# A decayed-attention and two-layer kernel: half-masks on two engine paths, a state scan that reads PSUM, reordered matrix groups and moved loads

## The diff under test

- The scores' blocks are kept in another order (`BLOCKS_OF`): the first eight are the chunks 0 to 3 of both heads, the last four the chunks 4 and 5. VectorE masks the first eight (1024 elements of a row in place of 1536). ScalarE copies the last four to SBUF, and GpSimd zeroes their upper triangles there with `affine_select`.
- ScalarE's copy `feed` of the added states is gone. TensorE writes them with the chunk innermost, and VectorE's scan reads them from PSUM.
- TensorE transposes five chunks of k in place of six, and its groups stand in another order: the scores are made in three parts, and the sum from states (`bring`) is split from `inside` and follows later. GpSimd scales q at the end of the step before.
- A bound on large decays is tested too (`cap`), from the scans' ends for most pairs.
- The first decays come from an array that is padded by the host, in two queues, ahead of the memsets; the first q go through ScalarE's queue. Rows of decays are 832 words apart in DRAM. VectorE takes over some memsets.
- The late token weights have four places in `out_rows` in place of two, and four of them are asked for in the first tile of the mixing without waiting for its product. `spare` moves from tile 2 to tile 4. `theta(0, 1)` moves into the tail of the pairs.

```diff
@@ pair_step
+        if o >= 0:
+            do.select(o)
         if p >= 0:
-            do.scale_q(p)
             do.back(p)
             do.by_token(p)
         if o >= 0:
             do.inside(o, 0)
-            do.keep(o, 0)
+        if p >= 0:
+            do.score(p, 0)
         do.scan_after(i)
         do.scale_k(i)
         do.spread(i)
+        if i < JUDGED_AT:
+            do.cap(i)
         if p >= 0:
             do.added(p)
+        if o >= 0:
+            do.bring(o, 0)
+            do.keep(o, 0)
         if piece is not None:
             do.high(piece)
-        if p >= 0:
-            do.feed(p)
...
         do.scan_before(i)
+        do.scale_q(i)
         if piece is not None:
             do.low(piece)
         do.refill(i)
         if p >= 0:
-            do.score(p)
-            if i == JUDGED_AT:
-                do.judge()
+            do.score(p, 1)
             do.mask(p)
             do.scan_state(p)
         if o >= 0:
             do.inside(o, 1)
+        if p >= 0:
+            do.score(p, 2)
+            do.mask_late(p)
+        if i == JUDGED_AT:
+            do.judge()
+        if o >= 0:
+            do.bring(o, 1)
             do.keep(o, 1)
@@ mix_batch
-            tile(do.theta, b, s + 1, last)
+            if not (isinstance(b, int) and b == 0 and s == 0):
+                tile(do.theta, b, s + 1, last)
...
-            if s == 2 and not last:
+            if s == 4 and not last:
                 do.spare(b)
@@ SyncE
         def load_weight(s):
-            if s == 0:
-                mixed.done(sp, 0)
-            for n in range(ATTENTION_PIECES + 2 * s, min(ATTENTION_PIECES + 2 * s + 2, len(pieces))):
+            for n in {0: range(7, 11), 2: range(11, 13), 3: range(13, 14)}.get(s, ()):
                 refill_piece(n)
...
+        sp.dma_start(a_in[0][half_of(0), :], a_first[half_of(0), :]).then_inc(got_a[0].sem, 16)
+        sp.wait_ge(pads, 1)
+        rows(k_in, k_rows, got_k, 0)
@@ GpSimd
+        def select(p):
+            late_copied.done(pool, p)
+            late = scores[p % 2][:, EARLY:, :]
+            pool.affine_select(out=late, in_=late, compare_op=ALU.is_ge, fill=0.0, base=0,
+                               pattern=[[0, len(BLOCKS_OF) - EARLY], [1, CHUNK]], channel_multiplier=-1).then_inc(selected.sem, 1)
@@ ScalarE
-        def feed(p):
-            kv_made.done(act, p)
-            stated.done(act, p - 2)
-            act.activation(state_in[p % 2][:, :, 0:ENTERED], added_state.rearrange("p (c e) -> p e c", e=HEAD_DIM),
-                           ACT.Copy).then_inc(state_fed.sem, 1)
+        def mask_late(p):
+            scored_late.done(act, p)
+            act.activation(scores[p % 2][:, EARLY:, :], weighed[:, EARLY:, :], ACT.Copy).then_inc(late_copied.sem, 1)
@@ VectorE
-            dve.tensor_tensor(scores[p % 2][:, :, :, :], weighed[:, :, :, :],
+            dve.tensor_tensor(scores[p % 2][:, 0:EARLY, :], weighed[:, 0:EARLY, :],
...
-                                   state_in[p % 2][:, :, :].rearrange("p e c -> p (e c)"),
+            dve.tensor_tensor_scan(state[p % 2][:, :, :].rearrange("p e c -> p (e c)"), added_state,
@@ TensorE
-                    ins = pe.matmul(added_state[half_of(g), c * HEAD_DIM:(c + 1) * HEAD_DIM], k_tokens[p % 2][:, c, half_of(g)],
-                                    v_in[p % 3][:, c, g, :], start=True, stop=True)
+                    ins = pe.matmul(added_state[half_of(g), :].rearrange("p (e c) -> p e c", c=CHUNKS)[:, :, c],
+                                    k_tokens[p % 2][:, c, half_of(g)], v_in[p % 3][:, c, g, :], start=True, stop=True)
```

More of the change, by code:

```diff
@@ L57 @@
 ENTERED = CHUNKS - 1
-LEAST = 0.625
+ROW = 832
+BLOCKS_OF = [(g, c) for g in range(2) for c in range(4)] + [(g, c) for g in range(2) for c in range(4, CHUNKS)]
+EARLY = 8
+LEAST, MOST, LARGEST = 0.625, 1.375, 1e5
 JUDGED_AT = PAIRS - 2
@@ L202, in nothing @@
     pass
-PLACES = """refill_piece scale_q back by_token inside keep scan_after scale_k spread added high feed compare scan_before low
-refill judge score mask scan_state decide store halve hold turn theta angle sines product round_z load load_first
-load_weight spare prepare mix sums end join front gate split back_ff fetch""".split()
+PLACES = """refill_piece back select by_token inside bring keep scan_after scale_k spread cap added high compare scan_before
+scale_q low refill score mask mask_late scan_state judge decide store halve hold turn theta angle sines product round_z load
+load_first load_weight spare prepare mix sums end join front gate split back_ff fetch""".split()
 Work = namedtuple("Work", PLACES, defaults=[nothing] * len(PLACES))
@@ L219, in piece_of, with compared_in @@
         return n if i % 2 == 0 and 0 <= n < ATTENTION_PIECES else None
+    def compared_in(i):
+        return [n for n in range(PAIRS) if n - (n > 1) - (n > 8) == i]
     def pair_step(i):
@@ L234, in pair_step @@
         do.spread(i)
+        if i < JUDGED_AT:
+            do.cap(i)
         if p >= 0:
             do.added(p)
+        if o >= 0:
+            do.bring(o, 0)
+            do.keep(o, 0)
         if piece is not None:
             do.high(piece)
-        if p >= 0:
-            do.feed(p)
-        for n in range(0 if i == 0 else i + 2, min(i + 3, PAIRS)):
+        for n in compared_in(i):
             do.compare(n)
+        if i in (JUDGED_AT - 1, JUDGED_AT):
+            do.cap(i + 1)
         do.scan_before(i)
+        do.scale_q(i)
         if piece is not None:
@@ L264, in pair_tail @@
         do.halve(0, 0)
-        do.scale_q(p)
         do.back(p)
+        do.select(o)
         do.by_token(p)
+        do.inside(o, 0)
         do.turn(0, 0)
@@ L280, in pair_tail @@
         do.inside(o, 1)
+        do.score(p, 2)
+        do.mask_late(p)
+        do.select(p)
+        do.bring(o, 1)
         do.keep(o, 1)
         do.store(o)
-        do.product(0, 0)
         do.halve(0, 1)
+        do.inside(p, 0)
         do.turn(0, 1)
         do.hold(0, 1)
+        do.product(0, 0)
+        do.bring(p, 0)
+        do.keep(p, 0)
         do.round_z(0, 0)
-        for half in range(2):
-            do.inside(p, half)
-            do.keep(p, half)
+        do.theta(0, 1)
+        do.inside(p, 1)
+        do.bring(p, 1)
+        do.keep(p, 1)
         do.store(p)
@@ L399, in layer @@
     x_rows = ring("x_rows", 2, [P, SEQ])
-    unused, quarter, least = (sb(x, [P, 1]) for x in ("unused", "quarter", "least"))
+    unused, quarter, least, most = (sb(x, [P, 1]) for x in ("unused", "quarter", "least", "most"))
     in_range, x_batch = (sb(x, [1, 1], mybir.dt.int32) for x in ("in_range", "x_batch"))
@@ L423, in layer @@
         resets = ps("resets", [P, 1024], part)
-        weighed = ps("weighed", [P, 2, CHUNKS, CHUNK], part)
+        weighed = ps("weighed", [P, len(BLOCKS_OF), CHUNK], part)
         turned = ps("turned", [P, 1024], part)
@@ L445, in layer @@
     spent = out_rows[:, :, :].rearrange("p f n -> p (f n)")
-    late_raw = [spent[:, u * FF_TILES // 2 * MODEL:][:, 0:MODEL_TILES * MODEL] for u in range(2)]
+    late_raw = [spent[:, u * SEQ:] for u in range(4)]
     SLOTS = [(part, hl) for part in range(2) for hl in range(2)]
@@ L473, in raw_of @@
     def raw_of(n):
-        ring_of = [t[:, :] for t in raw] if n < ATTENTION_PIECES else late_raw
-        return pieces[n].raw_of(ring_of[n % 2])
+        late = n - ATTENTION_PIECES
+        return pieces[n].raw_of(raw[n % 2][:, :] if late < 0 else late_raw[late % 4])
     def count(name, per=1):
@@ L492, in layer @@
     got_v = [count(f"got_v{u}", 16) for u in range(3)]
-    got_piece = [count(f"got_piece{u}", 16) for u in range(2)]
+    got_piece, got_late = ([count(f"got_{x}{u}", 16) for u in range(m)] for x, m in (("piece", 2), ("late", 4)))
     x_stored = [count(f"x_stored{u}", 32) for u in range(2)]
@@ L534, in layer, with late_pieces @@
     LAST, LAST_TILE, LAST_PAIR = BATCH - 1, BATCH * TOKEN_TILES - 1, PAIRS - 1
+    def late_pieces(s):
+        return range(ATTENTION_PIECES + 2 * s - 2, min(ATTENTION_PIECES + 2 * s, len(pieces))) if s else ()
     def is_last(b):
@@ L580, in refill @@
                 rows(q_in, q_rows, got_q, i + 1)
+            if i + 3 < PAIRS:
+                if i == 0:
+                    sp.wait_ge(later_pads, 2)
+                before_done.done(sp, i - 1)
+                measured.done(sp, i - 1)
+                rows(a_in, a_rows, got_a, i + 3)
+            if i + 1 < PAIRS:
+                load_v(i + 1)
             if i + 2 < PAIRS:
@@ L676, in back_ff @@
             sp.dma_start(y[b, half_tokens(half), :].rearrange("(a p) n -> p a n", p=P), y_out[half]).then_inc(stored[half].sem, 16)
+        sp.dma_start(a_in[0][half_of(0), :], a_first[half_of(0), :]).then_inc(got_a[0].sem, 16)
+        sp.wait_ge(pads, 1)
+        rows(k_in, k_rows, got_k, 0)
+        sp.wait_ge(pads, 3)
+        rows(a_in, a_rows, got_a, 1)
+        load_v(0)
+        sp.wait_ge(pads, 4)
+        rows(k_in, k_rows, got_k, 1)
+        sp.wait_ge(later_pads, 1)
```

(100 more changed lines are left out.)

115 lines of the change are left out of this document (61 added, 54 removed).

## The computation

```python
def _attn_ref(q, k, v, alpha):          # (4, 8, 768, 48) each, alpha in 0.8 .. 1.0
    for t in range(S):
        state = alpha[:, :, t, :, None] * state + einsum('bhd,bhe->bhde', k[:, :, t], v[:, :, t])
        y[:, :, t] = einsum('bhd,bhde->bhe', q[:, :, t], state)

def _moe_ref(x, w_theta, w_tok_r, w_tok_i, w_ch):   # x (4, 768, 384)
    theta = x @ w_theta
    y = einsum('ts,bsd->btd', w_tok_r, x * cos(theta)) + einsum('ts,bsd->btd', w_tok_i, x * sin(theta))
    u = x + y
    return u + maximum(u @ w_ch, 0.0)

def _moe2_ref(x, w_in, conv_w, w_out):              # d_ff 1024, 3 taps along the tokens
    h = maximum(x @ w_in, 0.0)
    gate = 1.0 / (1.0 + exp(-conv(h, conv_w)))
    return (h * gate) @ w_out

def reference(...):                     # the three in a row, the heads side by side as x
```

## The kernel as it stood

| | |
|---|---|
| median of 3 runs | 592.48 us (590.08 to 593.4) |
| the profiled execution | 589.34 us, span 587.2 us |
| PE busy | 547.8 us, 93% |
| DVE busy | 437.3 us, 74% |
| ACT busy | 269.1 us, 46% |
| POOL busy | 223.8 us, 38% |
| moved by DMA | 52.17 MB |

### One profiled run, no edit

One profiled execution on the slowest core, in us unless ns is written; L12 is line 12 of the kernel. 1 busy time (PEld: TensorE's weight loads), 2 busy tenths in 40 slices (PEclk: granted clock), 3 DMA queues, 4 the chain that ended last, 5 costly groups with the idle time before them and its releaser, 6 DMA issues.

```text
span 587.2 us, 11601 instructions
## 1 busy us (share of the span) xinstructions
PE 547.8 (93%) x4026; PEld 525.2 (89%) x4026; DVE 437.3 (74%) x658; ACT 269.1 (46%) x571; POOL 223.8 (38%) x194
## 2 busy tenths in 40 slices
PE   1899999899948999999999999999999999999996
PEld 0778777679948999999999998999999999999996
DVE  6699999855365846484648463889989899898984
ACT  3556555544333443334333454254554545545443
POOL 7466566512644124112321247023333333233332
PEclk9999999999969999999999999999999999999999
DMA  8999998512312210021002501120220202011011
GB/s 192 231 261 248 269 260 220 148 43 80 107 64 68 95 64 15 27 94 56 20 27 84 187 1 41 41 81 2 81 80 1 80 0 80 29 52 40 1 42 41
DMA packets 33914, 52.17 MB, mean 89 GB/s; under 512 B 3536, under 2 KB 23760, under 8 KB 33872
## 3 DMA queue, kind: packets, MB, share of 16 engines
q1 hardware_dynamic: 31472, 48.08, 28.6%
q10 hardware_dynamic: 2400, 3.54, 1.6%
HBM read 37.45 MB, written 14.16 MB: 88 GB/s over the span
## 4 chain that ended last, share of the span: by engine, by line
PE 68%; issue 19%; POOL 9%; DVE 2%; DMA 1%; ACT 1%; DVEq 0%; POOLq 0%; SPq 0%; ACTq 0%
PE y_bank L1174 19%; PE y_bank L1232 14%; PE x_bank L1220 7%; PE theta_bank L1220 6%; PE theta_bank L1163 5%; PE y_bank L1203 5%; PE weighed L1135 3%; PE x_sum L1101 3%; PE x_sum L1109 3%; POOL z L757 3%; POOL rest_w L719 2%; POOL z L737 2%; PE turned L1090 2%; PE turned L1118 1%; PE x_bank L1152 1%
## 5 line engine op out<-in xcount | busy, mean ns | idle before, releaser
L757 POOL TENSOR_TENSOR z<-x_tokens,z 128x384 fp32r<-128x384 f32 x64 | 68.5, 1070 | 147.8 <-ACT z L901 130.7
L1232 PE MATMUL y_bank<-first_w,z 128*128 128x384 f32 x576 | 112.2, 339 | 2.7 <-POOL z L757 2.7
L737 POOL TENSOR_TENSOR z<-z_full,z 128x384 fp32r<-128x384 f32 x48 | 48.8, 1037 | 161.5 <-ACT z L848 161.5
L1232 PEld LDWEIGHTS y_bank<-first_w,z 128*128 128x128 f32 x576 | 102.2, 188 | 3.6 <-POOL z L757 2.3
L1174 PE MATMUL y_bank<-rest_w,z 128*128 128x384 f32 x432 | 79.8, 343 | 3.1 <-POOL z L737 3.1
L1059 DVE SCALAR_TENSOR_TENSOR z_full<-out_rows,taps,x_rows 128x384 f32<-128x384 f32 x64 | 79.3, 1240 | 2.3
L1174 PEld LDWEIGHTS y_bank<-rest_w,z 128*128 128x128 f32 x432 | 76.5, 190 | 4.2 <-POOL z L737 2.2
L1174 PE MATMUL y_bank<-first_w,z 128*128 128x384 f32 x432 | 79.2, 341 | 0.0
L1174 PEld LDWEIGHTS y_bank<-first_w,z 128*128 128x128 f32 x432 | 75.7, 188 | 0.0
L1163 PE MATMUL theta_bank<-theta_w,x_t 128*128 128x384 f32 x216 | 43.7, 348 | 9.5 <-DVE x_t L975 9.5
L1163 PEld LDWEIGHTS theta_bank<-theta_w,x_t 128*128 128x128 f32 x216 | 39.4, 193 | 10.2 <-DVE x_t L975 10.0
(11 more groups left out here) (106 smaller groups left out, 1011.0 us busy)
## 6 DMA issues: line engine op xcount, KB each, us to landing
a_in<-in_a_rows SPq DMA_DIRECT2D x32, 146.2 KB, 4.4
k_in<-in_k_rows SPq DMA_DIRECT2D x32, 144.0 KB, 3.9
q_in<-in_q_rows SPq DMA_DIRECT2D x32, 144.0 KB, 4.3
v_in<-in_v_tokens SPq DMA_DIRECT2D x16, 288.0 KB, 4.4
x_scratch<-x_rows SPq DMA_DIRECT2D x32, 144.0 KB, 3.6
x_in<-x_scratch SPq DMA_DIRECT2D x24, 192.0 KB, 2.6
y<-x_all SPq DMA_DIRECT2D x7, 576.0 KB, 3.2
u_scratch<-u_sum ACTq DMA_DIRECT2D x6, 576.0 KB, 3.7
```

Of the source, the lines that this page charges most:

```text
L737: pool.tensor_tensor(z[s % 2][part][1][:, :], z_full[part][:, :], z[s % 2][part][0][:, :].bitcast(F32), ALU.subtract).then_inc(z_low.sem, 1)
L757: pool.tensor_tensor(g[k % 4][1][:, :], gated[k % 2], g[k % 4][0][:, :].bitcast(F32), ALU.subtract).then_inc(g_low.sem, 1)
L1232: ins = pe.matmul(out_bank[half][t][:, 0:MODEL], g[k % 4][gp][:, t * P:(t + 1) * P], out_w[wp][f], start=f == 0 and i == 0, stop=f == FF_T ...
```

## Expected

The prediction took TensorE, with VectorE close behind, to set the pace in the pairs, and a late w_in slice to stall batch 0's mixing; 4 + 1.5 + 1 + 10 = 16.5 us takes 592.5 to 576 us, range 567 to 584 us.

## On the chip

Change in run time: -2.7%.

The changed kernel takes 575.11 us (median of 4 runs, 574.74 to 576.85) beside 591.35 us before (4 runs, 590.08 to 593.4): a ratio of 0.9728, 95% interval 0.9689 to 0.9767, 16.2 us less.

The account below looks back on a forecast made before the run.

Parts of the forecast that it names:

- The main term: Mixing of batch 0: about 10 of 12.5 us come back once VectorE no longer stands still for the w_in slice.
- The term of the pairs: Pairs, where TensorE sets the pace: 0.3 us a step over 14 steps, 4 us saved.
- two causes: Mixing of batch 0: late weights asked for ahead and the slice two tiles later together bring back about 10 us.
- 0.14 us for one transpose less: Pairs, TensorE: one transpose in six dropped saves 0.14 us a step.
- 0.16 us for filled gaps: Pairs, TensorE: the new order fills about half of 0.96 us idle in three steps, 0.16 us a step.
- VectorE's relief: Pairs: the smaller mask takes about 0.58 us a step from VectorE, which only ends its share in the pace.
- The strongest way to a slower kernel: Pairs: GpSimd and DMA take the pace, 1.2 us more in each of 14 steps, ending at 596 us; slower 0.03.
- DMA, named as what may hold back a part of the gain: Pairs: DMA, already at a share of 1.02 with 258 GB/s, may hold back part of the 4 us.
- 1.5 us from an earlier first scan: Start: ScalarE waits 7.1 us for the first scan; padded decays in two queues should save 1.5 us.
- 1 us from the tail: Tail of the pairs: its reordering may give 1 us.

## Afterwards

### Why the prediction was right, and what it had wrong

I had forecast 576 us, from 4 us in the pairs, 1.5 us at the start, 1 us in the tail of the pairs and 10 us in the mixing of batch 0; the change took 575.1 us. The main term was right. The term of the pairs had the wrong sign. By the traces the parts are 3.3 us lost in the pairs, 3.8 us gained at the start and in the tail together, 10.6 us in the mixing of batch 0 and 2.6 us behind it. That 4 + 1.5 + 1 + 10 = 16.5 us lies within 0.3 us of the measured 16.2 us is luck: an error of 7.3 us in the pairs was made up by gains that the sum did not hold, and by 2.4 us between the medians and the traces.

- **The main cause of the gain is the place of one load in a queue.** The kernel before asked for a third of w_in in tile 2 of the mixing, in SyncE's queue behind late weights that wait for GpSimd's splits. VectorE, whose program has the high part of that slice ahead of the next tile's work, stood still for 10.4 us, TensorE then waited 7.7 us, and the granted clock fell to 0.88 and 0.82. The prediction put 10 us on it. Moving this step alone from tile 2 to tile 4 takes the kernel before from 590.4 to 582.8 us, and putting it back in the changed kernel costs 8.3 us against a like kernel on the same chip (583.9 beside 575.6 us), with a stop of VectorE of 8.1 us. In the traces the mixing of batch 0 falls from 59.9 to 49.3 us.
- **The prediction named two causes for it; only one shows.** It had the slice come late, and the late weights be asked for ahead. With the late weights asked for as before, and the slice in tile 4, the kernel takes 575.6 us beside 575.1 us, and the mixing of batch 0 49.3 us in both; with the late weights ahead and the slice in tile 2 it takes 583.9 us.
- **The pairs became slower, not faster.** The prediction took 0.14 us for one transpose less and 0.16 us for filled gaps from each step, 4 us in all. Both terms came about (0.80 to 0.70 us for the transposes, 0.28 us of gaps gone), but the step grew from 6.54 to 6.82 us: eleven steps cost 3.3 us more. The step of the prediction that failed was that the new order of the groups only fills gaps: it took the time of the scores as unchanged, since their 24 instructions are, and they went from 1.54 to 2.37 us. A matmul of the scores uses 64 of the 128 rows, a block of scores is two of them, and a block of head 0 next to one of head 1 costs together what one costs alone: two pairs (8 instructions) and two lone blocks (4 instructions) both take 0.64 us. The kernel before issued six pairs. The change puts the last four blocks into one PSUM bank and issues those of each head apart from the other's. Estimated from the groups of the traces, a group costs 0.19 us and then 0.225 us a pair or a lone block: two more groups are 0.38 us, four lone blocks for two pairs 0.45 us, together 0.83 us a step, which is what 1.54 to 2.37 us shows. Gaps (0.28 us), transposes (0.10 us) and sums (0.19 us) give 0.57 us of it back; the rest is the 0.28 us a step, within rounding. With the blocks paired again across banks, in two groups, the scores take 1.73 us, the step 6.41 us, and the kernel 570.4 us.
- The Trainium skill, TensorE: Matmul & The Clock Gate, section "The mechanism", has matmuls of different row groups overlap in the array. By that page a pair costs little more than one block; the traces agree (the two pairs and the two lone blocks of 0.64 us). The Trainium skill, TensorEngine Tiling (Array Packing), section "Gotcha 1: PSUM Pressure", says that different row tiles cannot access one PSUM bank at the same time. By that rule the new layout of the last four blocks forbids pairing them with one another; no run here tried it.
- **VectorE's relief was rightly given no value of its own.** It gave 0.53 us a step, and VectorE now waits 1.2 us a step. The strongest way to a slower kernel, GpSimd and DMA taking the pace, did not come about: GpSimd's select takes 0.63 us, and TensorE is busy for all of the stretch from 60 to 80 us. Nor did DMA, named as what may hold back a part of the gain: with the scores paired again it moved 271 GB/s in that stretch, beside 258 GB/s before, and TensorE did not wait for it. The 596 us given for the slower way do not follow from its terms: 592.5 - 16.5 + 17 is 593 us, or 597 us if the 4 us of the pairs go as well.
- **Start and tail came out larger than forecast, and the start not by the way given.** The prediction had 1.5 us from an earlier first scan and 1 us from the tail. Together the two gained 3.8 us: from the start to the first product of the mixing the traces differ by 0.5 us, and 3.3 us were lost in the steps between. How the 3.8 us divide depends on which group of scores is taken as the mark; the one that ends the masked scores of the third and the fourteenth pair gives 2.7 and 1.1 us. The first scan begins only 0.2 us earlier (5.24 and 5.02 us). The first scores begin 6.4 us earlier (17.10 and 10.73 us), and what the traces show in between is a wait of ScalarE: the kernel before compared the third pair's decays with the bound, and waited for them to 14.09 us, ahead of a copy that TensorE needs; the changed kernel makes the comparison behind the copy. The prediction has no term for that. How the gain divides among this, the first loads, their queues and the memsets was not tried, and like kernels differ by up to 2.3 us here.
- **A gain that no part of the prediction saw: 2.6 us behind batch 0.** A new constant of one word per partition moves the SBUF addresses of all tiles behind it. With that word alone, unused, the kernel before is faster by 0.4% (0.15% to 0.7%), the groups of 36 mixing matmuls take 6.49 in place of 6.60 us at the same granted clock, and the stretch behind batch 0 takes 393.7 in place of 396.3 us, as in the changed kernel. A second batch takes 58.6 in place of 59.2 us in the changed kernel.
- **Open:** the slice moved alone leaves 52.3 us for the mixing of batch 0, the whole change 49.3 us. Some 0.7 us are the faster groups (six times 0.11 us). The rest shows in tile 5, where TensorE waits 2.5 us and then runs a group at the lower clock (7.94 us), against a wait of 1.3 us and no fall. It is not the late weights and not the early theta: each put back leaves 49.3 us. The two traces show where the wait differs. TensorE's last group waits for GpSimd's low part of z, whose chain begins with VectorE's angle. In the changed kernel VectorE begins its two-input operation on the angle at 164.58 us, 0.2 us ahead of GpSimd's split of a weight, and it takes 0.67 us; with the slice moved alone it begins at 167.06 us, 0.9 us behind the start of the split, and takes 1.50 us. The angle is ready 3.3 us behind the start of tile 4's product in the first, 5.1 us in the second. What shifts the two engines against each other was not tried.

### What to carry to other kernels

Ask for each wait that is put down to a DMA when the load was issued and what stood ahead of it in that queue: a load that needs nothing can be late by what its neighbours wait for, and the cheapest cure is to move it and its consumer to where the queue is ahead. Before matmuls that use half of the rows are reordered or their outputs are laid out anew, see which of them run beside one another, since TensorE's busy time and instruction count do not show it and only the time of the group does. And when a change adds a small tile, compare the mean time of an instruction that was not touched: a shift of addresses can look like part of the gain.

### What the runs showed of the hardware

- **Addresses and matmul rate.** Four bytes per partition, reserved ahead of the operands, changed the groups of 36 matmuls from 6.60 to 6.49 us, 1.7%, with a granted clock of 1.00 in both. Which operand's address matters was not tried.
- **Short waits and the clock.** With the slice moved alone, TensorE waited 2.49 us, the granted clock was 0.89 from 170 to 185 us and the next group took 7.94 us. After a wait of 1.26 us in the changed kernel the clock stayed at 1.00 and the group took 6.49 us. But a wait of 2.39 us in the kernel with the unused word was not followed by a fall either: the clock was 1.00 from 181 to 190 us, and the group took 6.48 us. So the length of the wait alone does not tell:

```profile
184.18 6.48 PE L1174 MATMUL y_bank<-rest_w,z 128*128 128x384 f32 x36 [2.39 <-POOL z L737]
```

After stops of 7.7 us (the kernel before) and 5.7 us (the slice put back in the changed kernel) the nine matmuls of theta took 3.25 and 3.23 us, beside 1.75 us; the granted clock was 0.50 from 170 to 173 us in the first, the lower of the two levels.
- **VectorE beside GpSimd.** An operation of VectorE with two SBUF inputs takes 0.56 us alone and 1.50 us beside a split of GpSimd. The split (two instructions), and the operation, in the kernel before:

```profile
146.54 3.76 POOL L719 TENSOR_TENSOR rest_w<-out_rows,rest_w 128x768 fp32r<-128x768 f32 x2
...
149.22 1.50 DVE L990 SCALAR_TENSOR_TENSOR angle<-turns,angle 128x384 f32<-128x384 f32 x1
```

It ends at 150.72 us, 0.42 us behind the end of GpSimd's work at 150.30 us. The Trainium skill, SBUF — State Buffer, section "Who interferes with whom", says that such an operation and a GpSimd operation that reads SBUF exclude each other, and the later one is blocked until the first ends. The trace agrees: VectorE's time is what was left of GpSimd's, and a rest. It was not only operations with two inputs: in the changed kernel a TENSOR_SCALAR on the angle, with one SBUF input and 0.36 us elsewhere, took 1.89 us from 165.28 us on, beside a split.
